# Mask and row maximum of windowed attention in one fused VectorE instruction per tile

**Profiler page.** One profiled execution on the slowest core, in us unless ns is written; L12 is line 12 of the kernel. 1 busy time (PEld: TensorE's weight loads), 2 busy tenths in 40 slices (PEclk: granted clock), 3 DMA queues, 4 the chain that ended last, 5 costly groups with the idle time before them and its releaser, 6 DMA issues.

```text
span 606.7 us, 8850 instructions
## 1 busy us (share of the span) xinstructions
PE 565.0 (93%) x3120; PEld 471.0 (78%) x3120; DVE 241.1 (40%) x466; ACT 245.2 (40%) x491; POOL 255.8 (42%) x227
## 2 busy tenths in 40 slices
PE   3789899869999998999999999999899999899995
PEld 2688788747888886888888888888678888788884
DVE  4466676832232223433324312123554423733321
ACT  3478778734434332535344253332443221511110
POOL 7465563705565535558475484751162200000000
PEclk9999999969999998999999999999999999999999
DMA  9789792422233232232232352322111113222000
GB/s 177 138 149 172 119 218 58 118 88 85 89 104 104 70 104 69 71 104 70 70 104 71 104 174 71 103 69 71 52 53 70 69 70 103 82 76 70 35 17 36
DMA packets 86896, 55.76 MB, mean 92 GB/s; under 512 B 50768, under 2 KB 75344, under 8 KB 86480
## 3 DMA queue, kind: packets, MB, share of 16 engines
q1 hardware_dynamic: 85904, 52.18, 33.0%
q0 software_dynamic: 960, 3.15, 1.4%
HBM read 50.99 MB, written 3.15 MB: 89 GB/s over the span
## 4 chain that ended last, share of the span: by engine, by line
PE 82%; DVE 7%; ACT 6%; issue 2%; POOL 2%; ACTq 0%; DVEq 0%; POOLq 0%
PE bank L678 71%; PE bank L684 5%; ACT prob L516 2%; PE bank L696 2%; PE bank L738 1%; PE bank L725 1%; ACT kwin L508 1%; PE bank L713 1%; DVE row_neg L925 1%; ACT q_bd L497 1%; DVE q_bd L929 1%; DVE x L1044 1%; DVE row_max L920 1%; PE bank L699 1%; DVE kT L978 1%
## 5 line engine op out<-in xcount | busy, mean ns | idle before, releaser
L678 PE MATMUL bank<-xT,w1s 128*128 128x512 f32 x576 | 143.5, 399 | 4.1 <-POOL w2s L415 2.6
L678 PE MATMUL bank<-w2s,hs 128*128 128x512 f32 x576 | 139.3, 391 | 0.0
L678 PEld LDWEIGHTS bank<-xT,w1s 128*128 128x128 f32 x576 | 110.1, 193 | 28.3 <-POOL w2s L415 3.4
L678 PEld LDWEIGHTS bank<-w2s,hs 128*128 128x128 f32 x576 | 107.5, 188 | 22.7 <-DVE hs L1058 0.5
L678 PE MATMUL bank<-zs,tokT 128*128 128x512 f32 x432 | 104.1, 394 | 2.1 <-DVE zs L1108 2.1
L413 POOL TENSOR_TENSOR w1s<-w_raw,w1s 128x512 fp32r<-128x512 f32 x48 | 61.9, 1290 | 97.2 <-ACT w2s L554 97.2
L678 PEld LDWEIGHTS bank<-zs,tokT 128*128 128x128 f32 x432 | 79.6, 188 | 18.1 <-DVE tokT L1072 2.3
L612 ACT ACTIVATE hs<-bank 128x512 fp32r<-128x512 f32 x48 | 28.7, 598 | 155.6 <-PE bank L678 155.6
L1058 DVE SCALAR_TENSOR_TENSOR hs<-bank,hs 128x512 fp32r<-128x512 f32 x48 | 33.1, 690 | 137.5 <-ACT hs L612 137.5
L415 POOL TENSOR_TENSOR w2s<-w_raw,w2s 128x512 fp32r<-128x512 f32 x48 | 61.9, 1289 | 0.0
L636 ACT ACTIVATE tokT<-bank 128x384 fp32r<-128x384 f32 x48 | 21.2, 488 | 88.9 <-PE bank L684 88.9
(11 more groups left out here) (92 smaller groups left out, 689.6 us busy)
## 6 DMA issues: line engine op xcount, KB each, us to landing
w_raw<-in_moe_w_ch SPq DMA_DIRECT2D x96, 256.0 KB, 2.9
tok_raw<-in_moe_w_tok_r SPq DMA_DIRECT2D x12, 384.0 KB, 3.2
tok_raw<-in_moe_w_tok_i SPq DMA_DIRECT2D x12, 384.0 KB, 3.8
k_nat<-in_k SPq DMA_DIRECT2D x8, 384.0 KB, 4.6
q_nat<-in_q SPq DMA_DIRECT2D x16, 192.0 KB, 5.3
vblk<-in_v SPq DMA_DIRECT2D x4, 768.0 KB, 6.7
out<-y_out POOLq DMA_DIRECT2D x12, 256.0 KB, 2.3
vwin<-in_v SPq DMA_DIRECT2D x16, 176.0 KB
```

What stands on the lines that cost most here:

```text
L678: mm = pe.matmul(dst, lhs(a), rhs(b), start=first and i == 0, stop=last and i == 2)
```

**Old kernel.**

- median of the timed runs: 610.4 us
- this profiled execution, span: 606.7 us
- PE busy: 565.0 us (93%)
- DVE busy: 241.1 us (40%)
- ACT busy: 245.2 us (40%)
- POOL busy: 255.8 us (42%)
- PE busy in 60 to 75 us: 13.24 of 15 us
- DVE, ACT busy in 60 to 75 us: 10.42, 10.92 of 15 us
- granted TensorE clock, 0 to 120 us: 1.00
- granted TensorE clock, 120 to 150 us: 0.83

**Task.**

```python
batch, n_heads, seq, head_dim = 2, 8, 768, 64
block, window = 32, 16
k_sum = k.reshape(B, H, nb, block, D).max(axis=3)       # 24 block keys per head
v_sum = v.reshape(B, H, nb, block, D).mean(axis=3)
scores_l = scale * q @ k^T
mask_l = abs(pos[:, None] - pos[None, :]) < window
scores_s = scale * q @ k_sum^T + log(block)
scores_all = concat([where(mask_l, scores_l, -1e9), scores_s])
a = exp(scores_all - max(scores_all)); a = a / (sum(a) + 1e-9)
out = a @ concat([v, v_sum])
# then: x = x + relu(layernorm(x) @ w_ch1) @ w_ch2
# then: theta = x @ w_theta; y = w_tok_r @ (x cos theta) + w_tok_i @ (x sin theta)
#       u = x + y; out = u + relu(u @ w_ch)
```

**Patch.** The two mask matmuls per group and the mask's and identity's split copies go. Scores start from zero in PSUM. For each tile VectorE adds the float32 mask to the scores, writes the sum to a new SBUF buffer and takes the row maximum of it in the same instruction. The exponent reads that buffer, and the score banks are released by the maxima and not by the exponent. VectorE's loop over the groups is written out.

```diff
+    masked = at("masked", [P, 2, GROUP, P], F32, XT + 84224)
-            pool.wait_ge(mask_hi, 1)
-            pool.tensor_tensor(mask[:, 1], mask_raw[:, :, :], mask[:, 0].bitcast(F32), ALU.subtract).then_inc(mask_lo, 1)
...
                 for j in range(GROUP):
-                    last = act.activation(prob[:, r % 3, j], ps_scores[r % 2][:, j * P:(j + 1) * P], ACT.Exp,
+                    last = act.activation(prob[:, r % 3, j], masked[:, r % 2, j], ACT.Exp,
                                           scale=SCALE, bias=row_neg[:, r % 2, j:j + 1])
...
-                if counted(m) and m == 0:
-                    act.wait_ge(consts, 11)
-                    act.activation(mask[:, 0], mask_raw[:, :, :], ACT.Copy).then_inc(mask_hi, 1)
...
                 if past(n, 2):
-                    pe.wait_ge(exp_done, n - 1)
-                if counted(n) and n == 0:
-                    pe.wait_ge(mask_lo, 1)
-                    pe.wait_ge(identr_in, 1)
+                    pe.wait_ge(maxed, n - 1)
                 g = GROUP * (r % GROUPS)
-                for a in range(2):
-                    pe.matmul(ps_scores[r % 2][:, :], identr[:, :],
-                              mask[:, a, g:g + GROUP].rearrange("p j n -> p (j n)"), start=a == 0, stop=False)
                 for j in range(GROUP):
                     mm = three(ps_scores[r % 2][:, j * P:(j + 1) * P], lambda a: q_bd[:, r, a, j],
-                               lambda b: kwin[:, r // GROUPS, b, g + j], False, j == GROUP - 1)
+                               lambda b: kwin[:, r // GROUPS, b, g + j], True, True)
...
                 dve.wait_ge(scores_done, n + 1)
-                dve.tensor_reduce(row_max[:, r % 2], ps_scores[r % 2][:, :].rearrange("p (j n) -> p j n", j=GROUP),
-                                  AX.X, ALU.max).then_inc(maxed, 1)
-                dve.wait_ge(maxed, n + 1)
+                if counted(n) and n == 0:
+                    dve.wait_ge(consts, 11)
                 if past(n, 2):
                     dve.wait_ge(exp_done, n - 1)
+                g = GROUP * (r % GROUPS)
+                for j in range(GROUP):
+                    last = dve.tensor_tensor_reduce(
+                        out=masked[:, r % 2, j], in0=ps_scores[r % 2][:, j * P:(j + 1) * P], in1=mask_raw[:, g + j],
+                        scale=1.0, scalar=LOWEST, op0=ALU.add, op1=ALU.max, accum_out=row_max[:, r % 2, j:j + 1])
+                last.then_inc(maxed, 1)
+                dve.wait_ge(maxed, n + 1)
                 dve.tensor_scalar(row_neg[:, r % 2], row_max[:, r % 2], -SCALE, None, ALU.mult).then_inc(negated, 1)
...
-                if counted(m) and m == 0:
-                    dve.wait_ge(consts, 2)
-                    dve.tensor_copy(identr[:, :], ident[:, :]).then_inc(identr_in, 1)
...
-            over_groups(dve, attention, 0, N_GROUPS + 6)
+            for m in range(N_GROUPS + 6):
+                attention(m, m % 6)
```

More of the change, by code:

```diff
@@ L19 @@
 MASKED = -1.0e9
+LOWEST = -3.0e38
 WIN0 = 32
@@ L80, in longformer_block @@
     row_neg = at("row_neg", [P, 2, GROUP], F32, 25408)
-    identr = at("identr", [P, P], F32R, 25600)
     th = at("th", [P, 2, KD, D], F32R, 26112)
@@ L108, in longformer_block @@
     assert o <= XT + 32768, o - XT
-    mask = at("mask", [P, 2, QT, P], F32R, XT + 75776)
+    masked = at("masked", [P, 2, GROUP, P], F32, XT + 84224)
     xT = at("xT", [P, 2, 2, KD, TOK], F32R, XT)
@@ L153, in longformer_block @@
     scores_done, maxed, negated = sem("scores_done"), sem("maxed"), sem("negated")
-    identr_in, mask_hi, mask_lo = sem("identr_in"), sem("mask_hi"), sem("mask_lo")
     exp_done, p_turned, p_kept, pv_done = sem("exp_done"), sem("p_turned"), sem("p_kept"), sem("pv_done")
```

**After the run.** Run time went up by 1.4%.

The kernel after took 617.98 us, the median of 4 executions (616.71 to 621.96), against 610.53 us before. The ratio is 1.0139, with a 95% interval of 1.0102 to 1.0176: slower. The ratios leave out the few executions that the record marks as slow (four of twelve in the run with the exponent back on PSUM, one each in two other runs), while the medians in us take in all.

The account below looks back on a forecast made before the run. The prediction took a ScalarE and VectorE ring to bound steady-state attention groups, with TensorE pacing the pipeline's filling and drain. It summed +6.0 - 2.0 - 1.4 = +2.6 us, leaning upward to 613.5 us, range 607 to 621.

Parts of the forecast that it names:

- the sum: Attention stage: +6.0 us for the longer ring, -2.0 while the pipeline fills, -1.4 in the drain, together +2.6 us.
- the leaning: The forecast leaned upward from the +2.6 us sum, to 613.5 us, because the fused price was called a lower bound.
- the ring: ScalarE and VectorE bound each steady-state group's 3.27 us turn, TensorE not included; its growth was to cost +6.0 us.
- the drain: Last four groups, no queries turned: each loses a 0.70 us mask-matmul pair, at most 2.8 us; about half kept, 1.4.
- The price of the fused instructions: In the ring, four fused instructions of 285 ns, 1.14 us, replace one 0.68 us reduction: +0.46 us a turn.
- Thirteen of twenty: Of about 20 groups while queries are turned, key-window copies hide the growth in a third; 13 pay 0.46 us each.
- The exponent's change from PSUM to SBUF: ScalarE's exponent in the ring reads from SBUF after the change; taken as no change in time.
- The gain while the pipeline fills: Two mask-matmul pairs leave the chain in the filling pipeline, 1.19 us and about as much again: near 2.0 us gained.
- The rival: TensorE paces most groups; each of 24 loses some 0.3 us or more, ending near 604 us; faster by over 0.2%: 0.26.

**Why the prediction was right, and where its sum was wrong.**

The forecast was slower, 613.5 us with a range of 607 to 621. The kernel took 617.98 us, 1.39% more than before (interval 1.02 to 1.76%). It was right in direction and range, but the loss was 7.5 us where the sum said 2.6 (613.5 from the leaning). The sum put the ring too high and gave the drain the wrong sign; that these errors partly cancelled, and that the range took in the result, was in part luck, since the larger part of the loss is no term of the sum.

**The main cause.** The change costs twice. The larger part is TensorE's clock: without the mask matmuls TensorE is busy only some 3.4 of 5 us in places and waits up to 2.2 us at a time, its granted clock falls from 1.00 to 0.50, and the drain of the attention stage, the groups behind the last turned queries, runs at half speed (twelve score matmuls 2.75 us instead of 1.29, a group 4.74 us instead of 3.1). With two useless 128x512 matmuls per group put back, the changed kernel took 613.7 us at a mean clock of 0.986, and 615.4 at 0.983 when it was timed again, instead of 618.0 to 619.0 at about 0.96; in the last four groups alone they gave 5.3 us (613.7 against 619.0 on the same chip); and in a variant of the changed kernel without the small negation they took the ratio from 1.0049 to 0.9949. And with the mask matmuls left out and nothing else changed the kernel took 613.3 us, a ratio of 1.0050 (1.0021 to 1.0079): less work on TensorE, more time. The smaller part is the ring of VectorE and ScalarE, over 3 us of the 7.5 at equal clock (612.6 against about 609).

The half-speed drain needed both parts of the change. With the mask matmuls left out alone, TensorE waited 1.14 us as the drain began and the clock held at 1.00 for most of it: 28.8 us from the last kept queries to the first feed-forward matmul, against 27.8 before and 33.8 after. With the fused instructions as well, it waited 2.23 us there, and the clock stood at 0.50 for 20 us. This is what one trace of each shows; four more traces of kernels with the fused instructions and no spare matmuls, or with some that did not help, show the long stretch too.

**That the ring bounds the turning of queries: right.** The ring is keep the queries on ScalarE, their low part and the row maximum on VectorE, exponent on ScalarE, keep the next. Its turn grew from 3.27 to 3.64 us after (3.56 with the clock kept). Doubling the 0.68 us reduction in the kernel before raised its short turns from 3.2 to 3.8 us and the time by 1.7%, a part of which is a lower clock. Taking the small negation out of the ring lowered the time from 609.2 to 604.6 us.

**The price of the fused instructions, put at +0.46 us a turn: too large.** I multiplied the 285 ns of a like instruction by four and called that a lower bound; it was an upper one. Each does last 285 ns, but they start 0.20 us apart, overlapping as successive instructions of one engine do here; the link grew from 0.80 to 0.95 us, 0.15 us. The count was too large as well. Of 15 turns eight are short and pay in full; in the doubled-reduction run the other seven, held by the key-window copies or by a stalled negation, hid nearly all of it. Thirteen of twenty was the forecast. In place of the +6.0 us of the sum, the last 15 turns took 3.6 us more with spare matmuls keeping the clock (64.0 against 60.4 us), and 4.2 us more in the kernel after; this holds the exponent's longer time as well.

**The exponent's change from PSUM to SBUF, taken as free: wrong.** Four exponents of 128 columns take 1.28 us from SBUF and 1.14 from PSUM. That is about half of what the ring pays: with the exponent back on PSUM a turn was 3.43 instead of 3.56 us, and the time 2.4 us less at equal clock. The Trainium skill gives the reason, in VectorE: DVE Perf Modes, section "The TRN2 errata — SBUF-src ops pay a fixed extra latency per instruction": its table has for ScalarE a fixed 224 cycles per instruction with a source in SBUF, and 172 with one in PSUM. The trace agrees on the direction, with a mean of 390 ns for one exponent against 368; at one size only, it can't show that the difference is fixed.

**The gain while the pipeline fills, put at 2.0 us: about half.** The queries of the ninth group were kept at 40.94 us instead of 41.96, 1.0 us earlier. With the mask matmuls left out alone it was 40.06, of which 0.5 us come from an earlier start: some 1.4 us gained.

**The drain, put at a gain of 1.4 us: the step that failed.** TensorE does set the pace there, as I read, and its mask matmuls did leave the chain (three pairs of some 0.7 us, where the sum counted four). But the forecast took its other matmuls at their old speed. From the last kept queries to the first feed-forward matmul it was 27.8 us before and 33.8 after: a loss of 6.0 us. With the spare matmuls, and the clock at 0.50 for only 3.4 us while the last groups passed, it was 29.5. The warning stood in the page of before: its clock already fell to 0.83 in 120 to 150 us, behind thinner matmul work, and TensorE was busy only about 3.8 to 4 of 5 us in several stretches before that. The Trainium skill has it in TensorE: Matmul & The Clock Gate, section "What's actually happening": "activity releases the throttle". The traces agree in part: in the kernel after each fall stands behind a wait of 1.3 to 2.2 us, in slices busy 3.4 to 3.7 of 5 us, and with the spare matmuls one trace has one fall while the groups pass and the other two, behind waits of 1.2 and 1.5 us, each over after 3.4 us. But the half-speed drain went on while TensorE was counted as busy all the time. Nor do they give a limit: before, slices of 3.8 to 4 us and waits of 1.24 us kept the full clock, and with the reduction doubled one of 1.64 us did.

**The rival, that TensorE paces most groups and the change ends near 604 us: not what happened.** With TensorE relieved alone, short turns stayed at 3.2 us and the time rose.

**The small negation.** A 0.17 us instruction on four values was the link worth removing. It is a wait, a second latency, and it took 1.66 to 2.10 us where it met GpSimd's 2.4 us additions. The Trainium skill's page SBUF — State Buffer, section "SBUF: two separate sides", says of the pair of SBUF ports shared by VectorE and GpSimd that it is "an **exclusive lock**, not a bandwidth split". The stalls fit that: the row reduction (at most 0.69 us) and the fused instructions (at most 0.29), which read PSUM, never showed one. No run took GpSimd's additions away. Folded into the reduction of the kernel before, it gave 604.58 us (ratio 0.9924, 0.9894 to 0.9953), the lowest time measured. Folded into the fused instruction, with spare matmuls to keep the clock, it gave 605.48 us (0.9949, 0.9926 to 0.9972). The fused form then saves TensorE's work only for TensorE to need a filler.

**What stays open.** How the clock's loss divides between the 45 to 105 us stretch and the drain is known only roughly, since the falls differ from execution to execution (mean clocks of 0.950 to 0.967 in six executions of the kernel after), and some lie in the feed-forward stages, behind the change. Why the clock stays low through a drain in which TensorE is counted as busy, and comes back with spare matmuls in it, no run shows. Written out, VectorE's loop costs between nothing and 0.45%; the fused instruction inside the loop was not tried. And no run tells by itself what the earlier release of the score banks is worth, since the exponent's source moved with it.

**What to carry to other kernels.**

Find the ring first: if the engine you relieve is not in it, the relief buys nothing and the engine you load pays, so count the turns that pay from the starts of one repeated instruction. Before thinning TensorE's work look at its waits and its granted clock, because the matmuls that remain may take twice as long; a few spare matmuls in the thin stretch are a cheap test. Trace more than one execution if you can: here the falls of the clock changed from one to the next. And look at the smallest instructions of a ring: a scale and a sign can be folded into the instructions around them.

**What the runs showed of the hardware that I had not expected.**

- Taking 48 matmuls of 128x512 out of the attention stage lowered the mean granted clock from 0.986 to 0.965 and cost 3.4 us (609.83 to 613.28 us). Eight useless ones put in the right place gave 5.3 us back.
- A fused add-and-maximum of 128 columns from PSUM lasts 285 ns, as a plain two-operand instruction does, its accumulator is read out by a second instruction of 83 ns, and four in a row start 0.20 us apart.
- Its accumulator takes the value after the scale, so that a scale of -1/8 with a minimum yields the negated, scaled maximum; the instruction lasts 285 ns with it as without.
